# A fused recurrence, dense layer and expert kernel: crossed lanes for the questions, key transposes ahead of the second inverse product, gate fold turned round

## The edit

Three things are changed. For the second half of a step (`x = 1`) the questions and the answers are written to the other side's lanes, and since the four transfers to `xT` then find half of a unit's columns elsewhere, each is cut into two by half. `key_transposes(u + 1)` comes ahead of `whole_x(u - 1)` on TensorE, and `take_kT` ahead of `take_whole_x` on ScalarE. The gate product is computed with the gate weights held in the array and `w_out` streamed (6 products of 512 columns in place of 24 products of 8), spread over pieces 1 to 4 of turn 0; ScalarE copies the two rows of blocks out, and 8 transposes in piece 5 turn the result into the layout that was written before.

```diff
--- before.py
+++ after.py
@@ -160,6 +160,7 @@
         mod_row = sbuf(prep, "mod_row", [P, 2, E])
         mod_is = sbuf(prep, "mod_is", [P, 3, UNITS])
         mod_part = sbuf(prep, "mod_part", [P, 2, UNITS, E])
+        wgo = xT[0:E, 0:2, :].rearrange("p k n -> p (k n)")
         prep.close()
 
         hr = sbuf(work, "hr", [P, 2, FT, GROUP], F32R)
@@ -225,7 +226,7 @@
             return planes64[:, k:k + 1, :].to_broadcast([P, n, R])
 
 
-        names = """const_in wprep_in w_out_in w3_in w12_in wgo_done wgo_taken w34_done w34_upper w34_taken
+        names = """const_in wprep_in w_out_in w3_in w12_in wgo_done wgo_rows wgo_turned wgo_taken w34_done w34_upper w34_taken
             key_pad_clear state_clear squared summed rooted root_added
             scaled kn_ready mask_ready kb_ready kT_done kT_taken scores_done scores_taken rounded inv_begun
             nm_ready whole_ready t0_taken left_done whole_t_done whole_t_taken
@@ -325,7 +326,7 @@
 
         def gates_of(u, at):
 
-            return range(4 * at, 4 * at + 4) if u == 0 else range(0)
+            return {1: (0,), 2: (1, 2), 3: (3,), 4: (4, 5)}.get(at, ()) if u == 0 else ()
 
         def folds_of(u, at):
 
@@ -430,10 +431,11 @@
                 c, b, w = u // B, u % B, u % 2
                 sp.wait_ge(q["y_taken"], u + 2)
                 since(sp, q["x_ready"], KT * c)
-                for o, first, last, k in ((0, 0, 32, 0), (0, 32, D, 1), (1, 0, 16, 1), (1, 16, D, 2)):
-                    row = (o * D + first) * HH % P
-                    sp.dma_start(xT[row:row + (last - first) * HH, k, b * P:b * P + P],
-                                 yT[PAD * o + first:PAD * o + last, b]).then_inc(sent[b], 16)
+                for x in range(2):
+                    for o, first, last, k in ((0, 0, 32, 0), (0, 32, D, 1), (1, 0, 16, 1), (1, 16, D, 2)):
+                        row, lane0 = (o * D + first) * HH % P, PAD * (o ^ x)
+                        sp.dma_start(xT[row:row + (last - first) * HH, k, b * P + R * x:b * P + R * x + R],
+                                     yT[lane0 + first:lane0 + last, b, :, rows_of(x)]).then_inc(sent[b], 16)
 
             def load_w3(i):
 
@@ -496,7 +498,7 @@
 
 
             for b in range(B):
-                sp.wait_ge(sent[b], 64 * C)
+                sp.wait_ge(sent[b], 128 * C)
             sp.wait_ge(q["y_taken"], UNITS + 1)
             sp.dma_start(slots[:], a["slots"]).then_inc(q["slots_in"], 16)
             sp.dma_start(numbers[:], a["small"][:, M_STARTS:]).then_inc(q["b_in"], 16)
@@ -620,7 +622,7 @@
 
             pool.wait_ge(q["y_taken"], UNITS + 1)
             for b in range(B):
-                pool.wait_ge(sent[b], 64 * C)
+                pool.wait_ge(sent[b], 128 * C)
             nc.gpsimd.memset(index[:, NO_SLOT, 0:1], 0)
             nc.gpsimd.memset(index[:, NO_SLOT, 1:2], NO_TOKEN).then_inc(q["no_slot_set"], 1)
             pool.wait_ge(q["b_in"], 80)
@@ -728,7 +730,7 @@
                     act.wait_ge(q["state_ready"], d + 1)
                 for x, u in halves_of_step(d):
                     if u >= B:
-                        act.wait_ge(sent[u % B], 64 * (u // B))
+                        act.wait_ge(sent[u % B], 128 * (u // B))
                 for x, u in halves_of_step(d):
                     if d % B == 0 or d == UNITS:
                         last = nc.scalar.activation(yT[0:PAD + D, u % B, :, rows_of(x)],
@@ -744,7 +746,7 @@
             def split_x(c):
 
                 for b in range(B):
-                    act.wait_ge(sent[b], 64 * (c + 1))
+                    act.wait_ge(sent[b], 128 * (c + 1))
                 since(act, q["up_b"], FT * c)
                 if c == 0:
                     act.wait_ge(q["w34_done"], FT)
@@ -775,6 +777,11 @@
                 act.wait_ge(q["centred"], c + 1)
                 nc.scalar.activation(lt[:, 2], lt[:, 1], ACT.Exp).then_inc(q["exped"], 1)
 
+            def take_gate_rows(half):
+                act.wait_ge(q["wgo_done"], half + 1)
+                nc.scalar.activation(wgo[:, half * FF // 2:(half + 1) * FF // 2], psum[0:E, UP + half, :], ACT.Copy
+                                     ).then_inc(q["wgo_rows"], 1)
+
             def take_fold(i):
                 act.wait_ge(q["w34_done"], i + 1)
                 nc.scalar.activation(w34r[:, 0, i, :], psum[:, UP + i % 2, 0:WX], ACT.Copy
@@ -786,6 +793,8 @@
                                      ).then_inc(q["w_upper"], 1)
 
             def dense(u, at):
+                if u == 0 and at in (2, 4):
+                    take_gate_rows(at // 2 - 1)
                 for i in folds_ended(u, at):
                     take_fold(i)
                 for j in splits_of(u, at):
@@ -814,10 +823,10 @@
                 if live(u - 1):
                     take_whole_t(u - 1)
                 dense(u, 1)
+                if live(u + 1):
+                    take_kT(u + 1)
                 if live(u - 1):
                     take_whole_x(u - 1)
-                if live(u + 1):
-                    take_kT(u + 1)
                 if live(u):
                     take_right(u, 1)
                 dense(u, 2)
@@ -1017,7 +1026,7 @@
                                         ).then_inc(q["h_ready"], 1)
 
             def take_gate():
-                dve.wait_ge(q["wgo_done"], 1)
+                dve.wait_ge(q["wgo_turned"], 1)
                 dve.wait_ge(q["w_out_in"], 16)
                 nc.vector.tensor_copy(wo_x[:, :, DM:], psum[:, UP, 0:FT * E].rearrange("p (k e) -> p k e", k=FT)
                                       ).then_inc(q["wgo_taken"], 1)
@@ -1450,7 +1459,7 @@
                 for j in range(HH):
                     for x, u in halves_of_step(d):
                         for o in range(2):
-                            last = mm(y_of(slot_of(d, x))[lanes_of(o), j, :], state[lanes_of(o), u % B, j, :],
+                            last = mm(y_of(slot_of(d, x))[lanes_of(o ^ x), j, :], state[lanes_of(o), u % B, j, :],
                                       kq[lanes_of(o), question_slot(u), x, j, :], start=(j == 0), stop=True,
                                       skip_group_check=True)
                 last.then_inc(q["asked_done"], 1)
@@ -1462,7 +1471,7 @@
                 for j in range(HH):
                     for o in range(2):
                         for x, u in halves_of_step(d):
-                            mm(y_of(slot_of(d, x))[lanes_of(o), j, :], told[rows_of(x), o * HH + j, :],
+                            mm(y_of(slot_of(d, x))[lanes_of(o ^ x), j, :], told[rows_of(x), o * HH + j, :],
                                am[rows_of(x), 1 + u % RING, o, j, :], start=False, stop=True,
                                skip_group_check=True)
 
@@ -1490,11 +1499,18 @@
             def logit_columns(products):
                 pe.wait_ge(q["wprep_in"], 32)
                 for n in products:
-                    k, m = n // KT, n % KT
-                    last = mm(psum[:, UP, k * E:(k + 1) * E], woT[:, m, k * P:(k + 1) * P], wg[:, m, :],
+                    half, m = n // KT, n % KT
+                    last = mm(psum[0:E, UP + half, :], wg[:, m, :], woT[:, m, half * FF // 2:(half + 1) * FF // 2],
                               start=(m == 0), stop=(m == KT - 1))
-                if products[-1] == FT * KT - 1:
-                    last.then_inc(q["wgo_done"], 1)
+                    if m == KT - 1:
+                        last.then_inc(q["wgo_done"], 1)
+
+            def logit_transposes():
+                pe.wait_ge(q["wgo_rows"], 2)
+                for k in range(FT):
+                    last = nc.tensor.transpose(psum[:, UP, k * E:(k + 1) * E], wgo[:, k * P:(k + 1) * P],
+                                               planes[0:E, 0:E])
+                last.then_inc(q["wgo_turned"], 1)
 
             parts = ((0, 0), (0, 1), (1, 0))
 
@@ -1551,6 +1567,8 @@
             def dense(u, at):
                 if gates_of(u, at):
                     logit_columns(gates_of(u, at))
+                if u == 0 and at == 5:
+                    logit_transposes()
                 for n in folds_of(u, at):
                     fold(n // FT, n % FT)
                 piece = piece_of(u, at)
@@ -1575,10 +1593,10 @@
                 if live(u - 1):
                     whole_t(u - 1)
                 dense(u, 1)
+                if live(u + 1):
+                    key_transposes(u + 1)
                 if live(u - 1):
                     whole_x(u - 1)
-                if live(u + 1):
-                    key_transposes(u + 1)
                 if live(u):
                     first_pair(u)
                 dense(u, 2)
```

## The computation

```python
k_n = k / (np.linalg.norm(k, axis=-1, keepdims=True) + 1e-06)
for t in range(S):                      # S = 768, D = 48
    y[:, :, t] = np.einsum('bhd,bhde->bhe', q[:, :, t], state)
    v_old = np.einsum('bhde,bhd->bhe', state, kt)
    state = state + bt * np.einsum('bhd,bhe->bhde', kt, vt - v_old)
...
x = y.transpose(0, 2, 1, 3).reshape(B * S, H * D)          # 3072 x 384
h = (x @ w1) * (x @ w2) @ w3                               # d_ff = 1024
x = h @ w_out
...
logits = x @ w_gate + modality_bias[modality_id]           # 8 experts
e_idx = np.argmax(logits, axis=1)
for e in range(E):
    h = np.maximum(x[mask] @ moe2_w1[e], 0.0)
    out[mask] = gate_w[mask, None] * (h @ moe2_w2[e])
```

## Where the time went without the edit

| what | before |
|---|---|
| time, median of 3 runs | 916.18 us (914.41 to 917.54) |
| the profiled execution: its time, and its span in the trace | 916.15 us, 914.3 us |
| TensorE busy | 841.5 us, 92% of the span |
| VectorE, ScalarE, GpSimd busy | 489.4, 341.0, 327.1 us |
| TensorE busy from 130 to 550 us (turns with the dense layer) | 409.14 of 420 us |
| idle time of TensorE ahead of `L1371` (levels of the inverse), on VectorE's `corr` of `L938` | 14.3 us in 13 waits, the longest 2.3 us |
| answers and questions of one unit, `yT` to `xT`, four transfers | 2.49 us of the queue |
| questions (`L1453`) in all | 768 matmuls, 25.9 us busy |
| gate product (`L1494`) in all | 48 matmuls, 11.1 us busy |

### One profiled run, no edit

How to read it: one execution, slowest core, us unless ns; L and a number is a source line. 1 busy time by engine, 2 the same in 40 slices (tenths; PEclk the granted TensorE clock), 3 DMA queues, 4 the chain that set the end, 5 groups by cost and what they waited for, 6 DMA issues and landing times.

```text
span 914.3 us, 29619 instructions
## 1 busy us (share of the span) xinstructions
PE 841.5 (92%) x12005; PEld 693.1 (76%) x12006; DVE 489.4 (54%) x882; ACT 341.0 (37%) x628; POOL 327.1 (36%) x373
## 2 busy tenths in 40 slices
PE   4999889999999999999999999982699999999995
PEld 3665557788778877877788788881588999989985
DVE  2577657766676677667767732425473333333331
ACT  1444444444644454445535522311442222122220
POOL 6344445454434443444344203902032222222211
PEclk9999988999999999999999999995799999999998
DMA  7434211111121112111211110006501111111111
GB/s 257 131 106 137 84 53 45 41 41 40 40 75 41 40 40 74 41 41 40 75 32 31 26 56 17 35 16 254 215 29 45 44 34 43 41 43 40 37 44 30
DMA packets 44634, 58.35 MB, mean 64 GB/s; under 512 B 8424, under 2 KB 36856, under 8 KB 43616
## 3 DMA queue, kind: packets, MB, share of 16 engines
q1 hardware_dynamic: 40992, 46.15, 16.8%
q0 software_dynamic: 3520, 10.44, 3.7%
HBM read 42.41 MB, written 9.84 MB: 57 GB/s over the span
## 4 chain that ended last, share of the span: by engine, by line
PE 43%; DVE 3%; DMA 2%; issue 2%; POOL 1%; ACT 1%; DVEq 0%; POOLq 0%; ACTq 0%
PE banks L1662 12%; PE banks L1676 11%; PE banks L1515 8%; PE banks L1533 5%; PE banks L1693 2%; DMA xs<-kept_rows,index_now 1%; PE banks L1642 1%; ACT experts L854 1%; PE banks L1453 1%; DVE xr L1005 0%; PE banks L1465 0%; PE banks L1443 0%; DMA out<-ys,index_now 0%; PE banks L1371 0%; PE banks L1325 0%
## 5 line engine op out<-in xcount | busy, mean ns | idle before, releaser
L1515 PE MATMUL banks<-xr,w12r 128*128 128x512 f32 x864 | 222.6, 404 | 0.6 <-DVE xr L1005 0.5
L1515 PEld LDWEIGHTS banks<-xr,w12r 128*128 128x128 f32 x864 | 156.2, 189 | 37.2 <-DVE xr L1005 2.5
L1662 PE MATMUL banks<-experts,kept 128*128 x486 | 123.7, 409 | 8.9 <-DVE experts L1256 8.1
L1676 PE MATMUL banks<-experts,kept 128*128 x624 | 115.1, 340 | 0.0
L1662 PEld LDWEIGHTS banks<-experts,kept 128*128 128x128 f32 x486 | 92.2, 194 | 30.0 <-issue 9.6
L1533 PE MATMUL banks<-kept,hr 128*128 128x392 f32 x576 | 112.1, 346 | 0.0
L1676 PEld LDWEIGHTS banks<-experts,kept 128*128 128x128 f32 x624 | 107.3, 188 | 0.0
L566 POOL TENSOR_TENSOR kb<-keys,beta_sb 128x384 f32<-128x384 f32 x24 | 29.1, 1214 | 210.5 <-PE banks L1475 210.5
L1533 PEld LDWEIGHTS banks<-kept,hr 128*128 128x128 f32 x576 | 100.7, 188 | 2.0
L697 ACT ACTIVATE inv<-banks 128x512 f16<-128x512 f32 x96 | 57.1, 595 | 62.8 <-PE banks L1371 62.3
L931 DVE TENSOR_TENSOR picked<-inv,masks_sb 128x512 f16<-128x512 f16 x96 | 48.5, 505 | 50.4 <-ACT inv L697 49.9
(11 more groups left out here) (160 smaller groups left out, 1296.8 us busy)
## 6 DMA issues: line engine op xcount, KB each, us to landing
raw<-in_moe_w SPq DMA_DIRECT2D x6, 1536.0 KB, 7.6
kq<-in_qT SPq DMA_DIRECT2D x24, 256.0 KB, 2.7
vals<-in_v SPq DMA_DIRECT2D x25, 192.0 KB, 3.3
kept_rows<-rows SPq DMA_DIRECT2D x6, 770.0 KB, 4.8
kraw<-in_k SPq DMA_DIRECT2D x24, 192.0 KB, 2.5
w3T<-in_w3T SPq DMA_DIRECT2D x8, 512.0 KB, 4.7
w<-in_w SPq DMA_DIRECT2D x8, 384.0 KB, 3.9
xT<-yT SPq DMA_DIRECT2D x48, 64.0 KB, 2.3
```

Of the source, the lines that this page charges most:

```text
L1515: last = mm(psum[:, UP + w, :], w12r[:, p, w, k, j * P:(j + 1) * P], xr[:, r, k, :], start=(k == 0 and p == r), stop=(k == KT - 1 and p == 1))
L1662: last = mm(psum[:, f, :], xsr[:, w, p, k, :], experts[:, bass.ds(slot * (2 * WE) + at, FF // 2)], start=(k == 0 and p == r), stop=(k == K ...
L1676: last = mm(psum[:, 4 + w, 0:DM], hTr[:, p, k, :], experts[:, bass.ds(slot * (2 * WE) + at, DM)], start=(k == 0 and p == r), stop=(k == FT ...
```

## Expected

TensorE was taken to bound the turns, busy 409 of 420 us from 130 to 550 us. 916.2 us less 8.3 (questions) and 1.5 (key transposes), gate product 0, gave 906.4 us, range 903 to 912.

## Measured

The changed kernel takes 919.93 us, against 916.21 us for the kernel before (medians of 20 runs).

The account below looks back on a forecast made before the run.

Parts of the forecast that it names:

- questions' gain: TensorE's 32 question matmuls go round four array quarters, 1.06 to 0.68 us in each of 23 steps; 8.3 us counted.
- strongest way to slower: Sends double to eight transfers a unit, holding key loads or x's split 0.6 us in 24 turns; 921 us, chance 0.04.
- key transposes' gain: Reordered TensorE passage drops one small/full tile change, 0.1 us a turn, about 2 us; 1.5 us after waiting for the inverse.
- gate product at 0: Turn 0: twelve 512-column matmuls at early pace, 11.6 us against the old 11.1, plus 8 transposes; counted as 0.
- overrun of 1.3 us: Turn 0, piece 4 with two gate products overruns the level's wait by some 1.3 us; faster earlier pace would return it.

## Review

### Why the prediction was wrong

The forecast was 906.4 us, 1.1% faster, in a range of 903 to 912; the kernel came out at 919.93 us, 0.4% slower.

**The main cause: transfers that came late for the split of `x`.** The crossed lanes need eight transfers of a unit's answers to `xT` in place of four. The sync engine's queue takes 2.49 us to put out four and 5.76 us for eight in the turn shown by the traces. At the end of each group of four units ScalarE waits for the last of them before it splits `x`, and what stands behind it in ScalarE's order waits as well; TensorE then stood idle 2.25, 3.29, 1.46 and 1.63 us in four turns, where the kernel before has no such wait, and 3.8 us ahead of the dense products of two groups, where it had 0.5. With the transfers cut in two and nothing else changed, the kernel took 929.23 us, 12.3 us more than the 916.90 us of before in those runs. With the changed kernel's eight transfers a unit kept and sent in another order, the second halves of a unit first and the first halves of the next behind them, so that only four stand ahead of a split, it took 908.97 us, 11 us less than the changed kernel, and ScalarE's wait for transfers at the six splits fell from 16.2 to 1.4 us. The two runs show the cause from both sides. Not all of it is placed: of the 12.6 us between the two profiled executions 6.9 lie in turns 7 to 23 and 2.1 behind them, where the splits are, and 3.6 ahead of turn 7, where TensorE does not yet wait behind a split; what these come from is not shown.

**The step that failed** is that the sum had no term for the transfers. The prediction put the questions' gain at 8.3 us and the key transposes' at 1.5, and nothing against them. It did see the transfers double, from 2.49 to about 5 us of the queue, and named that as its strongest way to slower, at 921 us, with a chance of 0.04. It spread the loss over all 24 turns, as 0.6 us each. That this 921 lies near the measured 919.93 is luck in part, for the loss came in other places and was set off against other gains. In truth most turns did not feel it (turns 9, 12, 13, 16 and 20 became 0.36 to 0.43 us shorter), and turns 10, 14, 18 and 22 became 1.1 to 3.0 us longer. The trace of the kernel before had the answer:
```profile
219.27 0.60 SPq L435 DMA_DIRECT2D xT<-yT  x1
...
310.59 1.68 ACT L753 ACTIVATE xr<-xT 128x512 fp32r<-128x512 f32 x3 [0.20 <-DMA xT<-yT]
```
In turn 10 the last of the four transfers was issued at 219.27 us, a transfer of this kind landed a median 2.3 us after its issue, and ScalarE began the split at 222.39 us. That is some 0.8 us of slack, an estimate from these rows; in turn 14 there was none, and ScalarE already waited 0.20 us. Against this stand 3.3 us of queue to be added. One look at who waits for `xT` in such a turn would have turned the forecast round: about 2.5 us at each of six splits is some 15 us (an estimate; the transfers alone cost 12.3 us), against 8.3 us of gain.

**The questions' gain was right in kind and too large in sum.** The prediction held that questions which go round all four quarters of the array would take 0.68 us in place of 1.06 us; they took 0.63 us, and ordinary turns with dense work became 0.36 to 0.43 us shorter, against a forecast of 0.38. The Trainium skill says the same of the mechanism (TensorEngine Tiling (Array Packing), section Tiling Modes, Key Properties): tiles are independent, and different ones can load weights and multiply in parallel. The trace agrees: 32 matmuls took 1.06 us on two quarters and 0.63 us on four. In sum it was put at 8.3 us over 23 steps. With the transfers on time the crossed lanes alone brought 6.7 us (910.26 against 916.93 us). From turn 6 to turn 22 that kernel needs 346.0 us against 351.7 us, 0.35 us a turn, and from turn 0 to turn 5 it needs 99.4 us against 98.8 us, so nothing came out there. In those turns TensorE waits up to 2.3 us at a time for the first level of the inverse, and behind three of these waits four fold matmuls took 2.98 us in place of 1.58, as behind two of them before (2.78 and 2.98 us). With the transfers late the crossed lanes brought only 1.1 us (928.11 us with them and 929.23 us without, with ranges that overlap); why so little is not shown.

**The key transposes' gain was handed to a wait.** The forecast was 2 us off and 0.5 of it returned. With the lanes and the transfers put back, so that the new order and the turned gate product were left, the kernel took 915.10 us against 916.90 before. The passage did get shorter, 1.20 to 1.03 us between two dense pieces, but turns 7 to 22 took 351.3 us together against 351.7, and in the turns with dense work TensorE's wait for the first level's `corr` grew from 5.75 us in 8 waits to 9.07 us in 16. (In the whole execution it grew from 14.3 to 21.7 us, but the other 4.1 us lie in turns 0 to 5 and go with the gate product: with that put back and the transposes ahead, turns 0 to 5 have 8.4 us of it, as the 8.6 of before.) This wait ends a chain that starts with the scores: in turn 10 of the kernel before six operations of GpSimd for the masks and the first level, then the squares of the next keys, then VectorE's sum, pick and transpose. A faster TensorE between the scores and that point only arrives sooner. The questions lie outside this stretch, and their gain was kept; that this is the reason is argued from the order of the work, and no run separates it. Where the transfers are late the new order is worth much more: without the turned gate product, 919.33 us with it and 928.11 us without it. A small part of that is seen, transposes of 0.6 us that fill the wait in place of following it: the four turns with late splits are 1.4 us shorter together. The rest of the 8.8 us is not accounted for.

**The gate product at 0 was right, but not by the road that was told.** The prediction had turn 0 run at the slow pace, with an overrun of 1.3 us in the last piece with two products, and left room for a faster pace that gives it back. In the trace the later products do run faster (two matmuls in 1.02 us from 23.71 us on, and the four of the last piece in 1.88 us, where the first such piece took 3.47), and nothing overran. The start of `first_pair` in turn 1 came 20.59 us after that of turn 0 in the kernel before, and 16.48 us after it now. Then turns 2 and 4 gave it back, 17.74 to 22.08 us and 18.49 to 21.71 us: in turn 2 TensorE came early, waited 2.78 us for `corr`, and the four fold matmuls behind the wait took 2.98 us in place of 1.58. With the gate product put back the changed kernel took 919.33 us, with it 919.93 us, so 0 was right as a sum.

**An idle TensorE paid twice in places.** After the 2.25 us wait in turn 10 the nine dense matmuls took 3.43 us, where the same nine took 2.35 us after the longer wait of turn 14. Both rows:
```profile
231.76 3.43 PE L1531 MATMUL banks<-xr,w12r 128*128 128x512 f32 x9
...
321.62 2.35 PE L1531 MATMUL banks<-xr,w12r 128*128 128x512 f32 x9
```
The windows of these two stretches of the changed kernel (length; busy us and count of PE, PEld, DVE, ACT, POOL; granted clock; DMA share and GB/s):
```profile
231.70:237.70 6.00, 6.00 (x72) 4.54 (x66) 3.95 (x7) 2.77 (x6) 0.00 (x0) 0.80 0.01 3
321.70:327.70 6.00, 6.00 (x99) 4.45 (x100) 3.90 (x8) 3.05 (x7) 0.00 (x0) 1.00 0.00 0
```
The granted clock was 0.80 in the first, part of it at 1.2 GHz in place of 2.4, and 1.00 in the second. The Trainium skill describes this (TensorE: Matmul & The Clock Gate, section "HAM oscillation — how this bites in real kernels"): waits for data between bursts of products can drop the clock, so that the next burst starts slow. The trace agrees for turn 10 and shows no drop in turn 14, so a wait does not always bring it; in turn 10 it added 1.1 us to the wait of 2.25. The other runs fit: from turn 8 to turn 23 the granted clock is 1.00 in every turn of the kernel before and of the three kernels whose splits do not wait long, while each of the four kernels with late transfers has two to five turns below that, 0.89 to 0.99, all of them turns with a late split or the turn behind one.

### What to carry to other kernels

A change of layout that makes more transfers is priced at its consumer: find who waits for the last of them, read from the trace how long the data lay there before it was taken, and take that slack, not the queue's share of the turn, as the allowance. If there is none, order the transfers so that those whose consumer is next go first; here that alone turned 0.4% slower into 0.8% faster. And a shorter passage pays only if the chain that ends next runs through it: the same few tenths of a microsecond were kept outside the stretch that GpSimd's chain sets, and lost inside it.

### What the runs showed of the hardware

- The queue's time went by the number of transfers rather than by their size: one took a median 0.60 us of the queue, whole or half. Four of one unit took 2.49 us in most turns (up to 3.92), eight halves of the same bytes 5.05 to 6.98 us, and four halves ahead of a split 2.48 to 3.50 us. A half landed a median 1.9 us after its issue and a whole 2.3 us.
- 32 small float32 matmuls that alternate between two quarters of the array took 1.06 us, and 0.63 us when they went round all four.
- At the start of the run the granted clock stands at 1.00 while products run at half pace: in the kernel before from 14 to 20 us it is 1.00, and four key transposes take 1.08 us there against 0.65 us later. There the length of the rows, and not this column, tells the pace.
